# Turning whole input tiles, and turning the third slice of the next input one block of products later, in the expert stage of a fused attention and mixture kernel

### What is the reference?

```python
def _moe_ref(x, expert_emb, tau, w1, w2):
    ...                                        # x: 3072 x 384, w1: 8 x 384 x 1024, w2: 8 x 1024 x 384
    expert_idx = np.argmax(logits, axis=1)
    ...
    for e in range(E):
        mask = expert_idx == e
        h = np.maximum(x[mask] @ w1[e], 0.0)
        out[mask] = gate_w[mask, None] * (h @ w2[e])
    return out
```

### What does the change do?

The gather takes all 128 rows of each tile it gathers, and `lift_x` turns whole tiles, so that a bank is filled to 384 or 512 columns whatever the expert's number of columns; the copies out of the bank still take that number. `lift_first`, which turns the first expert's input, is as before. The third slice of the next input is turned behind down(6) and ahead of down(7), where it stood behind down(5).

```diff
-        def gather(j, at, i=0):
-            rows = RT[j] if not isinstance(i, int) or i < 2 else min(P, WN[i] - P * j)
-            g.indirect_dma_start(out=xg[j][0:rows, :], out_offset=None, in_=xd,
-                                 in_offset=bass.IndirectOffsetOnAxis(ap=at[0:rows, :], axis=0)
-                                 ).then_inc(xg_in[j], 16)
+        def gather(j, at):
+            g.indirect_dma_start(out=xg[j][:], out_offset=None, in_=xd,
+                                 in_offset=bass.IndirectOffsetOnAxis(ap=at, axis=0)).then_inc(xg_in[j], 16)
...
-                gather(j, idx[:, j:j + 1], i)
+                gather(j, idx[:, j:j + 1])
...
             for j in range(-(-n // P)):
-                m = min(P, n - P * j)
-                last = tr(bank[(6, 7, 6)[k]][:, P * j:P * j + m], xg[j][0:m, P * k:P * k + P], ident[0:m, 0:m])
+                last = tr(bank[(6, 7, 6)[k]][:, P * j:P * j + P], xg[j][:, P * k:P * k + P], ident[:])
             last.then_inc(p_xt, 1)
...
                 down(f - 2)
-                if more and f >= KF - 3:
+                if more and KF - 3 <= f < KF - 1:
                     lift_x(i + 1, f - (KF - 3), after, fast)
             down(KF - 2)
+            if more:
+                lift_x(i + 1, KD - 1, after, fast)
             down(KF - 1)
```

### Where does the old version spend its time?

The page is one execution under the profiler, slowest core; times in us unless marked ns, Lnnn a source line. Parts: engine busy times, 40 slices in busy tenths (PEclk is TensorE's granted clock), DMA queues, the critical chain, the costliest instruction groups (busy, mean ns, idle before and its releaser), DMA issues.

```text
span 714.3 us, 13437 instructions
## 1 busy us (share of the span) xinstructions
PE 681.6 (95%) x5277; PEld 611.0 (86%) x5278; DVE 306.1 (43%) x666; ACT 270.3 (38%) x586; POOL 337.6 (47%) x272
## 2 busy tenths in 40 slices
PE   5899999967989999999999999999999999999995
PEld 5788888855979999999999988888888888888885
DVE  7889998986611221212221344223223223233221
ACT  5788999872425344334342122111111111112110
POOL 5234444553656688687689356340530432410112
PEclk9999999987999999999999999999999999999998
DMA  9999896113462983452633042020020000000001
GB/s 193 206 194 201 213 206 171 69 71 117 174 213 79 260 320 116 158 201 72 226 76 102 37 151 73 12 96 12 24 96 0 22 22 11 22 11 1 22 23 44
DMA packets 130868, 77.08 MB, mean 108 GB/s; under 512 B 106000, under 2 KB 121128, under 8 KB 130800
## 3 DMA queue, kind: packets, MB, share of 16 engines
q1 hardware_dynamic: 121840, 61.08, 31.3%
q0 software_dynamic: 4032, 9.80, 3.7%
q10 hardware_dynamic: 4928, 5.29, 2.4%
HBM read 61.72 MB, written 14.44 MB: 107 GB/s over the span
## 4 chain that ended last, share of the span: by engine, by line
PE 78%; issue 12%; DVE 3%; POOL 2%; ACT 0%; POOLq 0%; DVEq 0%
PE bank L1662 46%; PE bank L1689 5%; PE bank L1690 5%; PE bank L1691 5%; PE bank L1429 4%; PE bank L1526 3%; PE bank L1467 3%; PE bank L1535 2%; PE bank L1477 2%; PE bank L1637 2%; PE bank L1514 1%; POOL out L661 1%; PE bank L1456 1%; PE bank L1420 1%; DVE hTl L1338 0%
## 5 line engine op out<-in xcount | busy, mean ns | idle before, releaser
L1662 PE MATMUL bank<-yh,ml 128*128 128x512 f32 x324 | 127.6, 394 | 0.0
L1662 PE MATMUL bank<-yh,mh 128*128 128x512 f32 x324 | 126.9, 392 | 0.0
L661 POOL DMA_INDIRECT out<-oo,ids x24 | 23.6, 985 | 197.3 <-DVE oo L1369 197.3
L602 POOL TENSOR_TENSOR wsp<-raw,wsp 128x1536 fp32r<-128x1536 f32 x28 | 97.6, 3510 | 27.1 <-ACT wsp L899 27.0
L1338 DVE SCALAR_TENSOR_TENSOR hTl<-bank,hTh 128x384 fp32r<-128x384 f32 (+4 forms) x64 | 37.1, 579 | 163.7 <-ACT hTh L881 163.4
L1662 PE MATMUL bank<-yl,mh 128*128 128x512 f32 x324 | 91.8, 392 | 0.0
L1662 PE MATMUL bank<-xh,wsp 128*128 128x384 f32 (+6 forms) x402 | 84.8, 347 | 3.7 <-issue 2.7
L951 ACT CAST gh<-t 128x512 fp32r<-128x512 f32 x36 | 22.3, 620 | 154.0 <-DVE t L1380 154.0
L1662 PEld LDWEIGHTS bank<-xh,wsp 128*128 128x128 f32 x402 | 71.3, 191 | 5.5 <-issue 4.3
L881 ACT ACTIVATE hTh<-bank 128x384 fp32r<-128x384 f32 (+4 forms) x64 | 32.6, 510 | 106.2 <-PE bank L1662 106.2
L1662 PEld LDWEIGHTS bank<-yl,mh 128*128 128x128 f32 x324 | 60.9, 188 | 13.6
(11 more groups left out here) (258 smaller groups left out, 1232.0 us busy)
## 6 DMA issues: line engine op xcount, KB each, us to landing
raw<-in_moe_w SPq DMA_DIRECT2D x14, 1536.0 KB, 6.7
nat<-in_k SPq DMA_DIRECT2D x32, 144.0 KB, 3.1
nat<-in_q SPq DMA_DIRECT2D x32, 144.0 KB, 4.1
vt<-in_v SPq DMA_DIRECT2D x32, 144.0 KB, 3.1
attention_rows<-xc SPq DMA_DIRECT2D x4, 1152.0 KB, 6.6
yT_ff<-expert_columns SPq DMA_DIRECT2D x6, 768.0 KB, 4.9
nat<-in_alpha SPq DMA_DIRECT2D x30, 144.0 KB, 3.8
stg<-in_moe_w SPq DMA_DIRECT2D x3, 1152.0 KB, 17.6
```

Source lines behind the costliest of these rows:

```text
L602: g.tensor_tensor(wsp[:, to, 1, n, part], raw[:, n, part], wsp[:, to, 0, n, part].bitcast(f32), ALU.subtract).then_inc(w_lo[n], 1)
L661: g.indirect_dma_start(out=out, out_offset=bass.IndirectOffsetOnAxis(ap=ids[:, i, 0:1], axis=0), in_=oo[i % 2][:], in_offset=None).then_in ...
L1662: last = mm(o, x, y, start=(n == 0), stop=(n == len(todo) - 1))
```

### What were the times without the change?

| | before |
|---|---|
| median of three runs | 718.96 us (716.21 to 719.14) |
| span of the profiled execution | 714.3 us |
| TensorE products (PE) busy | 681.6 us, 95% |
| TensorE weight loads (PEld) busy | 611.0 us, 86% |
| GpSimd (POOL) busy | 337.6 us, 47% |
| VectorE (DVE) busy | 306.1 us, 43% |
| ScalarE (ACT) busy | 270.3 us, 38% |
| mean granted TensorE clock | 0.985 of full speed |

### What was predicted before the run?

The prediction took TensorE's stream to bound the expert stage. Its terms, 2.7 us for the third slice and 3.3 us for narrow tiles, made 6.0 us: 718.96 - 6.0 = 713.0 us, range 710.3 to 716.5.

### Faster or slower?

New time over old: 0.9942, so faster.

| | before | after |
|---|---|---|
| median of six runs | 718.11 us (716.21 to 719.14) | 712.99 us (712.20 to 716.08) |
| span of the profiled execution | 714.3 us | 710.9 us |
| TensorE products (PE) busy | 681.6 us | 676.1 us |
| TensorE weight loads (PEld) busy | 611.0 us | 611.0 us |
| mean granted TensorE clock | 0.985 | 0.984 |

The changed kernel takes 0.9942 of the time before (95% interval 0.9922 to 0.9962): 0.0058 x 718 = 4.2 us less, with 2.7 to 5.6 us within the interval.

What follows compares the result with a forecast made beforehand.

Steps and rivals of the forecast that it cites:

- the wait of the third slice: Expert stage: the third slice's weight load waits seven times for VectorE's read of the shared bank; 0.39 us each, 2.7 us gone.
- The place of the limit: Expert stage: TensorE sets the time, its products following without gaps but for short stops at the turning of the next input.
- start the gathers later: Expert stage: GpSimd's start, later by one block, was claimed to lie behind slack of several us.
- ScalarE's copy of the third slice: Before the next expert's first products: takes about 0.5 us, leaving some 0.8 us of slack and no new wait.
- The narrow tile: Turnings of five of seven inputs, three slices each: 0.36 us against 0.14 for a whole tile; 15 x 0.22 = 3.3 us.
- all on TensorE's path: Expert stage: the whole 6.0 us from both kinds of stop lies on TensorE's path and should reach the end.

### Why the prediction came out, and where its sum did not

The main cause: two kinds of stop in TensorE's stream at the changes of expert are removed, the wait of the third slice until VectorE has read the first out of the bank that they share, and the stop at a tile of fewer than 128 rows. Over the last six changes of expert the stage took 189.78 us before and 185.04 after; with only the third turning moved it took 188.13, with only the whole tiles 186.67. At the first change nothing was gained and 0.99 us was lost, since there a taken branch, not the products, sets the time.

**The place of the limit was right.** The prediction took TensorE's stream as the bound and the other engines as having slack. GpSimd did start the gathers later, by about one block, and no product waited for it; ScalarE's copy of the third slice, which has one block less, held up no product of the next expert; in the changed kernel the weight loads of these turnings show no wait at all.

**The narrow tile was sized a little low.** It was put at 0.22 us for each of fifteen tiles, twelve of them in the last six changes; with whole tiles alone these twelve saved 3.11 us, 0.26 each. The weight load of the narrow tile stands still for 0.17 us, and the products behind it begin without the lead that their weight loads usually have:

```profile
282.13 0.65 PE L1637 MATMUL bank<-ident,xg 128*128 128x128 f32 x4
282.55 0.13 PEld L1637 LDWEIGHTS bank<-ident,xg 16*128 16x128 f32 x1 [0.17 <-issue]
282.71 1.00 PEld L1662 LDWEIGHTS bank<-xh,wsp 128*128 128x128 f32 x6
282.71 1.32 PE L1662 MATMUL bank<-xh,wsp 128*128 128x384 f32 x6
```

These are rows of the kernel before: the weight load and the product behind the narrow tile both start at 282.71, where a load is otherwise about 0.17 us ahead. A tile of 64 rows in place of 16 to 48 stopped just as long, fifteen times 0.17 us. The turnings of three whole tiles, which also go from 384 columns to 128 and back, have no such stop; that points to the rows rather than the columns, but a tile with all rows and fewer columns was not tried. The Trainium skill, TensorEngine Tiling (Array Packing), Key Properties, says that changing the tiling mode drains TensorE; the stops agree with that, but which mode the narrow tile selects no row shows.

**The wait of the third slice was sized too high.** It was put at 0.39 us, the idle time of the weight loads; moving the third turning alone saved 1.65 / 6 = 0.275 us. Part of that idle time is the lead that weight loads have over products. The products before show it:

```profile
285.80 0.34 PE L1691 MATMUL bank<-hTh,wsp 128*128 128x384 f32 x1
286.21 0.71 PE L1637 MATMUL bank<-ident,xg 128*128 128x128 f32 x4
```

They start 0.41 us apart, where 0.17 is usual there: 0.24 us, not 0.39, are lost. The two errors nearly cancel, which is luck: 7 x 0.275 + 15 x 0.26 = 5.8 us, beside the 6.0 that were forecast.

**The step that failed is "all on TensorE's path".** It counted a gain at seven changes of expert; only six are bound by products. At the first one TensorE's sequencer takes a branch to another part of the program, 6.3 us long before and 6.8 after, and TensorE runs out of products while it lasts. The wait stood in the trace before the change, the longest of TensorE's products between 165 and 400 us, and the prediction has no term for it:

```profile
PE bank L1662 <- issue: 2.7, 1, 2.7
```

The branch begins 1.2 to 1.4 us after VectorE starts to read the first turned slice, in every kernel that was run, moved or not, so moving the third turning doesn't bring it forward. From the first turning to the first product behind the branch it took 16.05 us before and 15.89 after: what the turnings gained, about 1.1 us, was waited away, and 2.71 us without products became 3.66. The branch itself was also longer where tiles are whole (6.8 us, with whole tiles alone too) than with the third turning moved alone (6.4); why stays open. After the longer wait the products ran longer at the lower of the two clocks (1.2 GHz in place of 2.4; the granted clock from 204 to 214 us was 0.67 of full speed, 0.83 before): from the first product of the second expert to its fourth first-layer block it took 8.82 us in place of 7.67, and 6.2 where the clock stayed up. Together the first change of expert, from the first turning to that block, took 0.99 us more instead of the 1.05 less that the prediction's terms give there (0.39 + 3 x 0.22), and the whole stage gained 3.75 us in the profile instead of 6.0.

That is shown, not only argued: with the two arms of the branch exchanged, so that the arm that runs follows without a jump, the first change of expert gains 1.13 us, and the change brings 5.91 us between the first turning and the second network (209.50 to 203.59). The exchange alone takes the kernel before from 716.98 to 712.84 us. The medians of the launches don't separate the two cases (the change brings 5.4 us with the arms exchanged, 5.1 with the arms as they were); the stretches of the profiles do. The Trainium skill, Runtime: NRT & Kernel Launch, Instruction fetch mechanics, says that a taken branch to code outside the sequencer's window has to fetch it by DMA before it goes on. The runs agree in this: taken, the branch cost 6.3 to 6.8 us, not taken 0.08 us.

**The predicted time was met better than the gain.** The forecast was 718.96 - 6.0 = 713.0 us, and the median was 712.99. That the two agree so closely is luck. The ratio of the two kernels says 4.2 us (2.7 to 5.6), and the forecast 6.0 lies outside that; the rest lies in the medians, which moved by 0.9 us for the kernel before alone (718.96 in three runs, 718.11 in six).

### What carries over to other kernels?

Turn and load whole tiles even where part of them is padding, if the neighbours in TensorE's stream are whole: a tile with fewer rows and columns cost 0.26 to 0.29 us more than a whole one here. Read a stop from the starts of the products, not from the idle time of the weight loads, which run ahead of them. And before a gain is multiplied by the number of places, look at each place for what ends last there: a wait that the profile gives to "issue", with a branch in the sequencer beside it, took here what was saved ahead of it, and putting the arm that runs first removed it (712.84 us against 716.98 with nothing else changed).

### What did the hardware show beside that?

- Taken branches of TensorE's sequencer took 3.3 to 6.8 us. The one at the first change of expert took 6.3 us before and 6.8 after, while the DMA engines were 0.95 and 0.90 busy; the jump at the end of the expert stage, in the kernels with the arms exchanged, took 3.3 us with a DMA share of 0.04, and was nearly hidden by the products still queued. A third stands ahead of the expert stage in both kernels: it skips an arm of the attention stage and took 3.4 us before (155.5 to 158.9 us, DMA share 0.57), and the next product starts just behind it, at 158.99. So the longest went with the busiest DMA engines, but not in proportion, and they are different jumps; that the DMA load is the cause was not tried, nor whether the third one costs time.
- A longer wait cost more than itself. 0.95 us more without products (3.66 against 2.71) came with another 1.15 us at the lower clock behind it (8.82 against 7.67 us for the same work). In the kernel with only the third turning moved, the wait was 2.98 us and the same work took 7.75; with tiles of 64 rows the wait was 3.07 us and the work took 8.92.
